# Rational layer with a lag of one tile between the engines in place of two, and the last pair's scaling in three separate passes

### What does this kernel compute?

```python
# attention: B=2, H=8, S=768, D=64 -> x [1536, 512]; queries see only keys of their cluster
# rational layer: w_in [512, 2048], w_out [2048, 512]
h = x @ w_in
P = a[0] + a[1] * h + a[2] * h2 + a[3] * h3      # h2 = h*h, h3 = h2*h
Q = 1.0 + np.abs(b[0]) * np.abs(h) + np.abs(b[1]) * h2
g = P / (Q + 1e-06)
x = g @ w_out
# experts: 8 of them, 512 -> 1024 -> 512, gates by 8 rounds of row and column scaling
out += P[:, e:e + 1] * (np.maximum(x @ w1[e], 0.0) @ w2[e])
```

### Which lines change?

Three things move, and nothing is added or removed in what is computed.

1. `mlp_step` on VectorE now works on two tiles: Newton step, quotient and low part of u - 1, and quad and numerator of u between them. ScalarE's step reads tile u, takes its reciprocal at once (which waits for VectorE's quad of the same tile), and then writes the high part of u - 1. `first_tiles` is gone, and the first piece of w_out is split by VectorE before the first Newton step. VectorE's chunk 1 is now written out (it was inside a loop over chunks 1 to 3; the loop now covers 2 and 3).
2. The result of chunk 0 leaves PSUM at the end of step f = 1 of chunk 1, those of chunks 1 and 2 in step f = 2 (all in step 3 before).
3. GpSimd's three passes for the last pair are tied to three different tiles: the add waits for 18 tiles (hidden(17)), the multiplication for 21 (hidden(20)), the low part for 24 (hidden(23)). ScalarE's part moves from step 4 to step 6 of chunk 1.

```diff
 # ScalarE
-            def mlp_step(c, f, reads=True):
+            def mlp_step(c, f):
                 u = c * FT + f
...
+                mlp_recip(u, f)
+                if f == 2 and not early and not first:
                     x2_hi_part(c - 1)
-                if (f >= 2 or not first) and not (isinstance(c, int) and u > NCH * FT):
-                    mlp_recip(u - 1, (f - 1) % FT)
-                if f >= 3 or not first:
-                    g_hi_part(u - 2, (f - 2) % FT)
+                g_hi_part(u - 1, (f - 1) % FT)
+                if f == 1 and early:
+                    x2_hi_part(c - 1)
...
 # VectorE
+                newton_a(u - 1, s1)
+                quad(u, s)
+                newton_b(u - 1, s1)
+                numer_a(u, s)
+                quotient(u - 1, s1)
+                numer_b(u, s)
+                if first:
+                    wout_piece_lo(f)
+                if f == 2 and not early and not first:
                     x2_lo_part(c - 1)
...
+                g_low(u - 1, s1)
+                if f == 1 and early:
+                    x2_lo_part(c - 1)
...
 # GpSimd, last pair
-            pool.wait_ge(hid_done, FT + AHEAD + 1)
-            x_scale(NP - 1)
+            pool.wait_ge(hid_done, FT + 2)
+            x_add(NP - 1)
+            pool.wait_ge(hid_done, FT + 5)
+            x_divide(NP - 1)
+            pool.wait_ge(hid_done, FT + 8)
             x_lo(NP - 1)
```

More of the change, by code:

```diff
@@ L951, in x2_hi_part @@
                     act.activation(x_chunk(XTh, c, d), ps[:, 4 + d, 0:HS], ACT.Copy).then_inc(x2_hi, 1)
[L953 removed]
+            def mlp_step(c, f):
                 u = c * FT + f
[L955 to L959, removed]
+                first, early = (isinstance(c, int) and c == x for x in (0, 1))
+                mlp_reads(c, f)
                 if first:
                     wout_piece_hi(f)
[L962 removed]
+                if isinstance(c, int) and c == 1 and f == 6:
                     x_hi(NP - 1)
[L964 removed]
+                mlp_recip(u, f)
+                if f == 2 and not early and not first:
                     x2_hi_part(c - 1)
[L966 to L969 removed]
+                g_hi_part(u - 1, (f - 1) % FT)
+                if f == 1 and early:
+                    x2_hi_part(c - 1)
             def first_reads(t):
@@ L1189, in g_low, with mlp_step @@
                                          op1=ALU.subtract).then_inc(g_lo, 1)
-            def mlp_step(c, f, reads=True):
+            def mlp_step(c, f):
                 u = c * FT + f
[L1193 to L1197, removed]
-                    x2_lo_part(c - 1)
[L1199 to L1220, removed]
-                wout_piece_lo(0)
-                g_low(0, 0)
-                quad(2, 2)
-                newton_a(1, 1)
-                numer_a(2, 2)
-                newton_b(1, 1)
-                numer_b(2, 2)
-                quotient(1, 1)
-                wout_piece_lo(1)
+                s, s1 = f % 4, (f - 1) % 4
+                first, early = (isinstance(c, int) and c == x for x in (0, 1))
+                newton_a(u - 1, s1)
[7 more added lines that the diff above has]
+                if f == 2 and not early and not first:
+                    x2_lo_part(c - 1)
+                g_low(u - 1, s1)
+                if f == 1 and early:
+                    x2_lo_part(c - 1)
             def x2_lo_part(c):
@@ L1271, in _ @@
             dve.tensor_tensor(wgs[:, :, E:2 * E], wgf[:], wgs[:, :, 0:E].bitcast(F32), ALU.subtract).then_inc(wg_ready, 1)
-            with dve.Fori(1, NCH) as c:
+            for f in range(FT):
+                mlp_step(1, f)
+            with dve.Fori(2, NCH) as c:
                 for f in range(FT):
                     mlp_step(c, f)
-            mlp_step(NCH, 0, reads=False)
-            mlp_step(NCH, 1, reads=False)
+            newton_a(NCH * FT - 1, (FT - 1) % 4)
+            newton_b(NCH * FT - 1, (FT - 1) % 4)
+            quotient(NCH * FT - 1, (FT - 1) % 4)
+            g_low(NCH * FT - 1, (FT - 1) % 4)
             lg = sk[:, 0:E * NT].rearrange("p (e t) -> p e t", e=E)
```

16 lines of the change are left out of this document (9 added, 7 removed).

### What does the profiler show before the change?

How to read it: one execution, slowest core, us unless ns; L and a number is a source line. 1 busy time by engine, 2 the same in 40 slices (tenths; PEclk the granted TensorE clock), 3 DMA queues, 4 the chain that set the end, 5 groups by cost and what they waited for, 6 DMA issues and landing times.

```text
span 1557.7 us, 25083 instructions
## 1 busy us (share of the span) xinstructions
PE 1531.5 (98%) x8297; PEld 1419.8 (91%) x8297; DVE 1048.8 (67%) x1828; ACT 576.4 (37%) x1219; POOL 558.6 (36%) x402
## 2 busy tenths in 40 slices
PE   8999999999999999999999999999999999999999
PEld 7988888999999998998989889989899999999997
DVE  6888887999888845446556656555555656565655
ACT  5888888887777520121111111111111111111111
POOL 3455653001000312984262343432443434425320
PEclk7999999999999999999999999999999999999999
DMA  4776674200000100110110110101101101011002
GB/s 116 176 188 166 159 180 126 92 1 1 1 1 14 45 24 14 41 41 28 41 53 15 41 35 27 47 13 41 41 27 41 40 27 41 13 41 55 14 14 81
DMA packets 74721, 84.27 MB, mean 54 GB/s; under 512 B 6768, under 2 KB 53008, under 8 KB 74640
## 3 DMA queue, kind: packets, MB, share of 16 engines
q1 hardware_dynamic: 74640, 83.33, 19.3%
HBM read 54.65 MB, written 3.19 MB: 37 GB/s over the span
## 4 chain that ended last, share of the span: by engine, by line
PE 91%; DVE 4%; issue 3%; ACT 2%; POOL 0%; ACTq 0%; DVEq 0%; POOLq 0%
PE ps L778 11%; PE ps L780 11%; PE ps L779 11%; PE ps L671 9%; PE ps L670 9%; PE ps L669 9%; PE ps L597 4%; PE ps L581 3%; PE ps L706 3%; PE ps L707 3%; PE ps L708 3%; PE ps L624 3%; PE ps L626 3%; PE ps L625 2%; PE ps L538 1%
## 5 line engine op out<-in xcount | busy, mean ns | idle before, releaser
L1364 DVE SCALAR_TENSOR_TENSOR acc<-ps,gate,acc 128x512 f32<-128x512 f32 x372 | 278.9, 750 | 186.1 <-PE ps L780 184.2
L778 PE MATMUL ps<-w2h,hh 128*128 128x512 f32 x768 | 299.1, 389 | 0.7 <-DVE acc L1361 0.7
L779 PE MATMUL ps<-w2l,hh 128*128 128x512 f32 x768 | 299.0, 389 | 0.0
L780 PE MATMUL ps<-w2h,hl 128*128 128x512 f32 x768 | 299.0, 389 | 0.0
L1001 ACT ACTIVATE hh<-ps 128x384 fp32r<-128x384 f32 x256 | 119.6, 490 | 371.3 <-PE ps L671 210.5
L1327 DVE SCALAR_TENSOR_TENSOR hl<-ps,hh 128x384 fp32r<-128x384 f32 x256 | 141.3, 553 | 94.6 <-ACT hh L1001 88.5
L1039 ACT ACTIVATE p1s<-ps 128x384 f32<-128x384 f32 x56 | 27.5, 492 | 452.9 <-PE ps L671 452.9
L780 PEld LDWEIGHTS ps<-w2h,hl 128*128 128x128 f32 x768 | 144.2, 188 | 30.2
L778 PEld LDWEIGHTS ps<-w2h,hh 128*128 128x128 f32 x768 | 144.2, 188 | 29.1 <-DVE acc L1361 1.1
L779 PEld LDWEIGHTS ps<-w2l,hh 128*128 128x128 f32 x768 | 144.2, 188 | 28.1
L671 PE MATMUL ps<-XTh,w1l 128*128 128x384 f32 x448 | 150.7, 336 | 0.0
(11 more groups left out here) (171 smaller groups left out, 3361.4 us busy)
## 6 DMA issues: line engine op xcount, KB each, us to landing
raw<-in_w SPq DMA_DIRECT2D x64, 256.0 KB, 3.2
raw<-in_w SPq DMA_DIRECT2D x32, 512.0 KB, 3.6
K<-KH SPq DMA_DIRECT2D x30, 192.0 KB, 4.5
Q<-QH SPq DMA_DIRECT2D x30, 192.0 KB, 4.9
win_raw<-in_w_in SPq DMA_DIRECT2D x16, 256.0 KB, 4.1
Kraw<-in_kT SPq DMA_DIRECT2D x8, 384.0 KB, 3.1
Qraw<-in_qT SPq DMA_DIRECT2D x8, 384.0 KB, 4.3
vraw<-in_v SPq DMA_DIRECT2D x8, 384.0 KB, 3.4
```

The costliest lines, as they stand in the source:

```text
L778: pe.matmul(o, lh, w2h[b][:, fh, :], start=(fh == 0), stop=False)
L779: pe.matmul(o, lh, w2l[b][:, fh, :], start=False, stop=False)
L780: last = pe.matmul(o, ll, w2h[b][:, fh, :], start=False, stop=(fh == 1))
L1364: dve.scalar_tensor_tensor(out=acc[:, tt, :], in0=y, scalar=g, in1=acc[:, tt, :], op0=ALU.mult, op1=ALU.add).then_inc(y_added, 1)
```

### How fast was the old version?

| | us |
|---|---|
| median of 3 runs (lowest, highest) | 1558.09 (1557.00, 1559.72) |
| the profiled execution | 1559.48 |
| its span, first to last instruction | 1557.7 |
| TensorE busy | 1531.5, 98% of the span |
| VectorE, ScalarE, GpSimd busy | 1048.8, 576.4, 558.6 |

### What was expected?

TensorE, busy for 98% of the span, was taken as the bound, so only its waits could pay. 1.96 - 0.06 + 0.84 = 2.7 us won takes 1558.09 to 1555.4 us; range 1552.8 to 1558.5.

### Faster or slower?

Run time stayed within half a per cent, down by 0.19%.

The changed kernel takes 1555.17 us (median of 22 runs, 1549.92 to 1557.17). The kernel before took 1557.49 on the same chip (22 runs, 1555.01 to 1559.76). The ratio is 0.9981, 95% interval 0.9974 to 0.9988: 1.9 to 4.0 us of gain by the ratio, 3.0 in the middle, where 2.7 was forecast.

What follows compares the result with a forecast made beforehand.

Steps and rivals of the forecast that it cites:

- TensorE's three waits: In the rational layer, 1.96 us ahead of mlp_out(1), 1.74 ahead of mlp_out(17), 0.84 ahead of mlp_out(18).
- Change 1, start of chunk 0: Ahead of mlp_out(1): low part 1 written at 282.2, wanted at 283.95, so the wait goes and 1.96 us are won.
- Changes 2 and 3, tile 17: Ahead of mlp_out(17): the multiplication holds tile 17's Newton step; 1.8 us lost where 1.74 was lost before.
- rival A: At mlp_out(17): the multiplication isn't in the way, no wait; gain 4.5 us, time 1553.6; chance 0.15.
- The wait at tile 18: Ahead of mlp_out(18): no pass falls on the next low part's step any more, so the 0.84 us goes.
- The two passes that were to be hidden: GpSimd's add and low part: cost VectorE at most 1.8 and 1.9 us, covered by 3.1 and 2.4 to spare.
- Rival B: The add or low part finds less spare time, TensorE waits up to 1.8 us more; gain 0.9, 1557.2; chance 0.20.
- Rival C: In chunk 0 the VectorE-ScalarE loop exceeds the 0.67 us open, each of some 14 tiles grows; slower, up to 1561; chance 0.08.
- Chunks 2 and 3: First tiles of these chunks: low part 1 at about H + 3.7 against 6.27 wanted; no wait, nothing won.

Runs made afterwards that it cites:

- the lag of one alone: The changed kernel with GpSimd's three passes for the last pair back in one piece behind hidden(20), ScalarE's part in step 4: 1559.13 us.
- the one with both: The changed kernel with the passes behind hidden(24), 25 and 27 and chunk 0's result taken out in step 2: 1553.43 us, layer 293.22.
- the passes apart alone: The kernel before with only GpSimd's three passes moved behind hidden(17), hidden(20) and hidden(23), ScalarE's part in step 6: 1558.56 us.
- the copies: The changed kernel with four or eight small unused ScalarE copies ahead of each high part of tiles 0 to 14: 1551.51 and 1561.61 us.
- the kernel with the result in step 2: The changed kernel with chunk 0's result taken out of PSUM in step 2 instead of at the end of step 1: 1553.18 us.
- The kernel with eight copies and a lag of two: The kernel before with eight small unused ScalarE copies ahead of each high part of tiles 0 to 14: 1563.52 us.
- passes later: The changed kernel with GpSimd's three passes behind hidden(24), 25 and 27, ScalarE's part in step 9: 1551.97 us; in a second comparison 1553.21 us.
- four copies and a lag of one: The changed kernel with four small unused ScalarE copies ahead of each high part of tiles 0 to 14: 1551.51 us.

### Why was the prediction right, step by step?

**The bound.** It held that only TensorE's three waits could be won, 4.54 us in all, and that the rest of the program would pass it on whole. The best kernel here won 4.54 in the layer (297.76 - 293.22), and from the layer's end to the span's end it is 992.8 us before and after (992.4 to 993.1 in all profiles).

**Change 1, start of chunk 0: as forecast.** The 1.96 went. Low part 1 was to be written at 282.2 in the time frame of before; it was written at 280.82 + 0.55 = 281.37, and with 1.06 for the earlier end of the attention that is 282.43. TensorE had it with 1.5 us to spare rather than 1.7. The 0.24 is a wait that the prediction had ruled out ("if VectorE never waits for ScalarE in that list"): quad of tile 1 started at 273.64, 0.24 behind its place in the list, when ScalarE had read that tile's bank (it had itself waited 0.35 for hidden(1)). It cost nothing, as there was room:

```profile
280.82 0.55 DVE L1183 SCALAR_TENSOR_TENSOR gl<-TC,gh 128x384 fp32r<-128x384 f32 x1
```

**Changes 2 and 3, tile 17: as forecast, the later terms 0.1 us lower.** With H, the start of hidden(20), at 347.67 - 4.18 = 343.49:

| | forecast | measured |
|---|---|---|
| four steps on chunk 0's result start | H + 0.73 | H + 0.72 |
| multiplication starts, ends | H + 2.45, 4.39 | H + 2.44, 4.28 |
| Newton step of tile 17 starts, ends | H + 2.60, 4.80 | H + 2.59, 4.71 |
| low part 17 written | H + 7.94 | H + 7.85 |
| TensorE's wait | 1.70 | 1.63 |

The one term that was off is the duration of the multiplication, 1.84 where 1.94 was taken from the earlier trace rows. Right behind the add, as in the earlier trace rows and with the lag of one alone, it takes 1.94; by itself 1.83 to 1.86 (2.18 in one kernel, the one with both). The row was that of a pass in other company. That the wait exists at all was tested by moving the pass (wait 0.08), so the cause is shown and rival A is out: its time was real and reachable, but not with the pass tied to hidden(20).

By the Trainium skill ("SBUF — State Buffer", section "Who interferes with whom") the second of the two to start waits until the first is done. A full run of 0.55 behind the pass would end the Newton step at 347.77 + 0.55 = 348.32. The row has 348.20, which is 0.43 behind the pass. The sizes from the earlier trace rows carried over. Which instructions are held agrees with the page: all in the rows here have both inputs in SBUF.

**The wait at tile 18: as forecast,** gone.

**The two passes that were to be hidden: hidden, though the add in another way than I wrote.** The add was priced at 1.8 on VectorE with 3.1 spare. It met VectorE's piece of w_out and low part (332.96 to 334.11) and was itself held: 2.51 us long in place of 1.84. Then it held the subtraction for the router's weights, 128x32, at 334.24: 1.72 in place of 0.19, so 1.5 us to VectorE, with 3.1 in hand at that place. The kernel with the passes apart alone shows what it costs without the cover: 0.91 to TensorE. The low part cost VectorE 2.13 - 0.61 = 1.5 at 364.02 and nobody waited. Rival B's mechanism is real, as the wait ahead of mlp_out(16) of the kernel with the result in step 2 shows again; in the changed kernel its condition wasn't met.

**Rival C's slack: the step with a mistake in it.** I took quotient, high part, reads, quad for the tightest loop, with 0.55 open. The tighter one was left out: quotient 0.61, handoff 0.03, high part 0.52, handoff 0.03, and then the **low part** of the same tile, 1.19 us, against the 0.53 + 0.53 + 0.60 that VectorE has to issue until then (1.66). That is 0.47, as the copies measured twice (0.60 - 0.13 = 0.47 and 0.97 - 0.50 = 0.47). The point from which a tile's time grows is therefore at 0.47 + 0.12 = 0.59 and not at 0.67. The conclusion stood, since nothing in the changed kernel comes near either, and the price above that point has the form that I gave it. Nothing here tests the chance of 0.08; that its slack came out within 0.1 us of the one worked out speaks for a small one.

**Sum.** 2.7 forecast, 2.81 in the layer, 3.0 (1.9 to 4.0) by the ratio. The forecast time of 1555.4 stood on the median of three runs, 1558.09, which was 0.6 above that of 22; the gain between the medians was 2.3. The two differences nearly cancel, so that 1555.17 lies 0.2 from the forecast is luck; the layer's 2.81 against 2.7 is not.

What the sum doesn't say: its terms hold inside the whole change and are not the worth of its parts. Alone, one gives 1.05 and the other -0.37.

**Chunks 2 and 3: nothing, as forecast.** mlp_out of their first tiles starts 0.09 to 0.10 late in both kernels, and there is no other wait.

### What carries over to other kernels?

Where the bound engine is busy for 98% of the time, list its few waits and trace each back to one late instruction: what a reordering can win is the sum of these waits, and one row tells which other engine's pass makes the instruction late. A pass of GpSimd that holds VectorE costs its full length at a place where VectorE is late and nothing where it has time in hand, so tie it to an event at which the lag has been won back, some tiles behind a bulk step and not beside it. When two engines hand a tile back and forth, write down every cycle through both, with the shortest first, before calling one the tightest; and where a change is smaller than the scatter of the runs, compare start-to-start distances on the bound engine, which here repeated within 0.03 us.

### What did the runs show that I had not expected?

**A long wait of TensorE costs more than itself.** Behind the waits of 2.46, 2.82 and 3.25 us in the layer the granted clock fell from 2.4 to 1.2 GHz for 3.4 us; behind those of 1.24 to 1.89 us it stayed full. The kernel with eight copies and a lag of two, around its wait, which ended at 287.48:

```profile
284.00:287.00 3.00, 0.83 (x5) 0.51 (x3) 3.00 (x7) 3.00 (x14) 0.00 (x0) 1.00 0.91 335
287.50:290.50 3.00, 3.00 (x9) 3.00 (x10) 3.00 (x7) 2.97 (x14) 0.00 (x0) 0.50 0.03 10
290.50:294.50 4.00, 4.00 (x24) 4.00 (x24) 4.00 (x9) 3.97 (x15) 0.00 (x0) 0.96 0.01 2
```

Nine products in 3 us instead of 17. It cost 1.5 to 1.6 us in each of the three kernels, part of which came back where the other engines caught up in that time. In the changed kernel the same columns stay at 1.00 behind its wait of 1.65:

```profile
351.50:354.50 3.00, 3.00 (x18) 3.00 (x19) 2.93 (x7) 2.47 (x6) 0.00 (x0) 1.00 0.00 0
```

The attention has more such cases: the clock fell behind waits of 2.10 (passes later) and 2.29 us (eight copies, lag of two). It also fell behind two waits of 0.85 and 0.89 us that were only 0.3 apart, as here in the second run of the passes later, at 94.73:

```profile
94.80:98.10 3.30, 3.30 (x12) 3.20 (x13) 1.74 (x3) 2.29 (x6) 2.13 (x2) 0.50 0.76 190
```

In other profiles it stayed full behind such a pair. So three short waits may be better than one of their sum, if they lie well apart. What decides was not tested.

**Where a part of the scatter of the runs comes from.** hidden(0) started at 261.87 us in one profile and at 267.89 in another, though the instructions ahead of it are the same in all of them. The granted clock of the first 40 us differs. The kernel before (first two rows), and the one with four copies and a lag of one, whose hidden(0) was the earliest:

```profile
0.00:20.00 20.00, 15.34 (x71) 13.89 (x72) 10.81 (x27) 11.22 (x20) 4.81 (x9) 0.82 0.66 180
20.00:40.00 20.00, 18.93 (x105) 17.96 (x105) 14.85 (x25) 12.97 (x29) 9.08 (x8) 0.75 0.22 56
```

```profile
0.00:20.00 20.00, 16.47 (x79) 15.14 (x80) 10.93 (x27) 11.22 (x20) 4.78 (x9) 0.83 0.69 175
20.00:40.00 20.00, 17.88 (x123) 16.02 (x123) 17.35 (x29) 16.80 (x37) 10.94 (x10) 1.00 0.43 103
```

With the full clock from 20 us on, the kernel had issued 123 products in that stretch where the other had 105. It had its first 200 products behind it at 40.05, the other at 44.13: 4.1 us ahead there, and 5.3 at hidden(0). But the first 40 us are not all. The second run of the passes later had the full clock from 20 us on as well:

```profile
20.00:40.00 20.00, 17.90 (x126) 16.06 (x126) 17.53 (x29) 15.82 (x36) 10.96 (x10) 1.00 0.39 98
```

It was through 200 products at 41.03 and still reached hidden(0) only at 265.92. From there to hidden(0) the profiles take 221.5 to 224.9 us, with the clock full but for one spell of 3.4 us in some of them, and with different waits. What sets the clock at the start, and what makes up the rest, stays open.
